# Twenty-four attention and MoE tiles written out, in place of a loop over six

**Profiler page.** The page is one execution under the profiler, slowest core; times in us unless marked ns, Lnnn a source line. Parts: engine busy times, 40 slices in busy tenths (PEclk is TensorE's granted clock), DMA queues, the critical chain, the costliest instruction groups (busy, mean ns, idle before and its releaser), DMA issues.

```text
span 910.2 us, 18995 instructions
## 1 busy us (share of the span) xinstructions
PE 843.0 (93%) x5349; PEld 714.5 (79%) x5350; DVE 456.7 (50%) x1545; ACT 436.1 (48%) x1031; POOL 422.1 (46%) x538
## 2 busy tenths in 40 slices
PE   3999999989999899999999469999999999997995
PEld 2678888969988788988888458888888888876884
DVE  4786677747677477776776543131231312333110
ACT  5665666646566466756665123242332423333221
POOL 4875655545665455566542806161061610627400
PEclk9999999999999999999999779999999999999998
DMA  9742333222233413323104266152161521636110
GB/s 273 202 106 60 95 101 98 72 74 72 71 104 89 103 49 94 80 72 96 46 25 151 101 202 210 45 185 81 40 208 55 184 81 41 207 120 216 46 38 20
DMA packets 39042, 95.82 MB, mean 105 GB/s; under 512 B 5677, under 2 KB 7725, under 8 KB 38960
## 3 DMA queue, kind: packets, MB, share of 16 engines
q1 hardware_dynamic: 30624, 74.62, 28.5%
q0 software_dynamic: 4160, 12.61, 3.6%
q10 hardware_dynamic: 4176, 7.63, 3.1%
HBM read 80.14 MB, written 15.76 MB: 105 GB/s over the span
## 4 chain that ended last, share of the span: by engine, by line
PE 78%; DVE 6%; issue 4%; ACT 3%; POOL 2%; DMA 1%; ACTq 0%; DVEq 0%; POOLq 0%; SPq 0%
PE HB L1448 17%; PE XB L1317 13%; PE HB L1291 13%; PE bank L1469 12%; PE bank L1473 6%; PE bank L1255 3%; PE bank L1458 3%; PE bank L1240 2%; PE bank L1257 2%; PE bank L1241 2%; DVE LTl L939 2%; PE bank L1230 2%; PE HB L1332 2%; PE bank L1231 2%; ACT LTh L670 2%
## 5 line engine op out<-in xcount | busy, mean ns | idle before, releaser
L453 POOL TENSOR_SCALAR prob<-prob,rinv 128x260 f32<-128x260 f32 x192 | 91.0, 486 | 184.9 <-DVE rinv L887 184.9
L1201 DVE TENSOR_TENSOR hTl<-bank,hTh 128x512 fp32r<-128x512 f32 x56 | 38.7, 692 | 184.4 <-ACT hTh L833 180.4
L620 ACT ACTIVATE prob<-prob,nmax 128x260 f32<-128x260 f32 x192 | 96.9, 507 | 70.2 <-DVE nmax L870 70.1
L577 POOL DMA_INDIRECT out<-yr,ids x28 | 28.7, 1025 | 164.6 <-issue 164.3
L828 ACT ACTIVATE hbuf<-HB 128x512 f32<-128x512 f32 x56 | 33.5, 598 | 125.3 <-PE HB L1448 125.3
L870 DVE CUSTOM_DVE_ANT_0 prob<-bank,mask 128x260 f32<-128x260 f32 x192 | 74.9, 425 | 24.4 <-issue 15.8
L553 POOL TENSOR_TENSOR WL<-est,WH 128x1024 fp32r<-128x1024 f32 x32 | 76.5, 2391 | 2.7
L551 POOL TENSOR_SCALAR WH<-est 128x1024 fp32r<-128x1024 f32 x32 | 33.6, 1050 | 88.6 <-DMA est<-w 88.5
L628 ACT COPY pts<-bank 128x512 f32<-128x512 f32 x96 | 55.8, 581 | 31.2 <-PE bank L1241 31.2
L1230 PE MATMUL bank<-KH,qs 128*128 128x260 f32 x192 | 58.9, 326 | 12.8 <-POOL mask L403 10.7
L939 DVE TENSOR_TENSOR LTl<-HB,LTh 128x512 fp32r<-128x512 f32 x48 | 33.1, 689 | 74.8 <-ACT LTh L670 74.7
(11 more groups left out here) (170 smaller groups left out, 2106.5 us busy)
## 6 DMA issues: line engine op xcount, KB each, us to landing
est<-w SPq DMA_DIRECT2D x64, 512.0 KB, 4.3
kraw<-kT SPq DMA_DIRECT2D x48, 264.0 KB, 4.1
qraw<-qT SPq DMA_DIRECT2D x48, 256.0 KB, 5.1
xs<-routed ACTq DMA_DIRECT2D x29, 257.0 KB
vt<-v SPq DMA_DIRECT2D x24, 256.0 KB, 2.7
routed<-padrow SPq DMA_DIRECT2D x8, 257.0 KB, 3.6
wst<-w_in SPq DMA_DIRECT2D x4, 512.0 KB, 7.0
wso<-w_out SPq DMA_DIRECT2D x4, 512.0 KB, 6.9
```

Source lines behind the costliest of these rows:

```text
L453: pool.tensor_scalar(prob[:, h, :], prob[:, h, :], rinv[:, h:h + 1], 1.0, ALU.mult, ALU.mult).then_inc(normed, 1)
L620: act.activation(prob[:, h, :], prob[:, h, :], ACT.Exp, bias=nmax[:, h:h + 1], scale=-1.0, accum_out=esum[:, h, 0:1]).then_inc(exped, 1)
```

**Old kernel.**

| what | value |
|---|---|
| time, median of 3 | 912.52 us |
| time of the profiled execution | 911.86 us |
| its span in the trace | 910.2 us |
| instructions in the trace | 18995 |
| TensorE (PE) busy | 843.0 us, 93% |
| VectorE (DVE) busy | 456.7 us, 50% |
| ScalarE (ACT) busy | 436.1 us, 48% |
| GpSimd (POOL) busy | 422.1 us, 46% |
| chain that ended last | PE 78%, DVE 6%, issue 4%, ACT 3%, POOL 2% |
| queues that load instructions | q8: 34 packets, 0.56 MB; q14: 48 packets, 0.39 MB |

**Reference program.**

```python
# q, k, v: (4, 8, 768, 64); n_sink 4, window 128
scores = q @ k.T / 8, kept where (key < n_sink) or (0 <= query - key < window)
x = softmax(scores) @ v                      # -> x: (3072, 512), 24 tiles of 128 rows

h = x @ w_in                                 # (512, 1024)
solu = h * softmax(h)
x2 = layernorm(solu) * g_ln @ w_out          # (1024, 512)

expert = argmax(x2 @ w_gate)                 # 8 experts
out = gate * (relu(x2 @ w1[expert]) @ w2[expert])   # w1: (8, 512, 1024), w2: (8, 1024, 512)
```

**Modification.** The loops over `Fori` of the first part become Python loops on all five engines, so that every iteration is written out. The tile number is then a Python integer everywhere: counts of semaphore waits and addresses are constants in place of values computed in registers. The waits, their order and the arithmetic stay as they are. In GpSimd's and VectorE's functions of this part, several calls of `stand` (an increment of a semaphore on which nobody waits) go as well.

```diff
-    LOOPS = (NT - 4) // NQ
...
             def load_k(a, par):
 
-                if not isinstance(a, int) or a >= 2:
+                if a >= 2:
                     sp.wait_ge(k_low, a - 1)
                 for half_ in range(2):
                     sp.dma_start(kraw[par][D * half_:D * half_ + D, :, :],
-                                 kT[bass.ds(a, 1), :, :].rearrange("a d (h c) -> (a d) h c", h=H)).then_inc(k_in[par], 16)
+                                 kT[a:a + 1, :, :].rearrange("a d (h c) -> (a d) h c", h=H)).then_inc(k_in[par], 16)
...
-            with sp.Fori(1, NB - 1) as b:
-                load_batch(b, sp.snap(b * NQ), False)
-            load_batch(NB - 1, NT - NQ, True)
+            for b in range(1, NB):
+                load_batch(b, b * NQ, b == NB - 1)
             load_v(NT - 1, 1)
...
             def normalise(a, p):
 
                 pool.wait_ge(inverse, HP * a + p + 1)
-                stand(pool)
...
-            with pool.Fori(0, LOOPS) as u:
-                for j in range(NQ):
-                    iteration(pool.snap(NQ * u + (2 + j)), j % 2, None, True, True, True, (5 + j) % NQ)
-            for t in range(2 + NQ * LOOPS, NT - 2):
+            for t in range(2, NT - 2):
                 iteration(t, t % 2, None, True, True, True, (t + 3) % NQ if t + 3 < NT else None)
...
-                act.wait_ge(k_in[par], 32 * (a // 2 + 1) if isinstance(a, int) else act.snap(32 * (a // 2)) + 32)
+                act.wait_ge(k_in[par], 32 * (a // 2 + 1))
...
-            with dve.Fori(0, LOOPS) as u:
-                for j in range(NQ):
-                    iteration(dve.snap(NQ * u + (2 + j)), j % 2, (4 + j) % NQ, True, True, True, True)
-            for t in range(2 + NQ * LOOPS, NT - 2):
+            for t in range(2, NT - 2):
                 iteration(t, t % 2, (t + 2) % NQ, True, True, True, True)
...
-                    if not isinstance(a, int) or H * a + h >= 2:
+                    if H * a + h >= 2:
                         pe.wait_ge(masked, H * a + h - 1)
...
-            with pe.Fori(0, LOOPS) as u:
-                for j in range(NQ):
-                    iteration(pe.snap(NQ * u + (2 + j)), True, True, True, True, (3 + j) % NQ)
-            for t in range(2 + NQ * LOOPS, NT - 1):
+            for t in range(2, NT - 1):
                 iteration(t, True, True, True, True, (t + 1) % NQ)
```

More of the change, by code:

```diff
@@ L287, in load_q @@
                     sp.dma_start(qraw[par][D * half_:D * half_ + D, :, :],
-                                 qT[bass.ds(a, 1), :, :].rearrange("a d (h c) -> (a d) h c", h=H)).then_inc(q_in[par], 16)
+                                 qT[a:a + 1, :, :].rearrange("a d (h c) -> (a d) h c", h=H)).then_inc(q_in[par], 16)
             def load_kq(a, par):
@@ L294, in load_v @@
             def load_v(a, par):
-                if not isinstance(a, int) or a >= 1:
+                if a >= 1:
                     sp.wait_ge(weighted, HP * a)
-                sp.dma_start(vt[par][:, :], v[bass.ds(a, 1), :, :].rearrange("a p n -> (a p) n")).then_inc(v_in[par], 16)
+                sp.dma_start(vt[par][:, :], v[a:a + 1, :, :].rearrange("a p n -> (a p) n")).then_inc(v_in[par], 16)
             def load_vs(b, first):
@@ L455, in copy_sinks @@
             def copy_sinks(a):
-                if not isinstance(a, int) or a > 0:
+                if a > 0:
                     pool.wait_ge(sink_T, a)
                 pool.wait_ge(normed, H * a + H)
-                stand(pool)
                 for r in range(2):
@@ L497, in iteration @@
             def iteration(t, par, i, att, moe, row, ahead=None):
-                first = isinstance(t, int) and t == -1
-                second = isinstance(t, int) and t == 0
+                first = t == -1
+                second = t == 0
                 if att:
@@ L600, in split_k_high @@
             def split_k_high(a, par, i):
-                act.wait_ge(k_in[par], 32 * (a // 2 + 1) if isinstance(a, int) else act.snap(32 * (a // 2)) + 32)
-                if not isinstance(a, int) or a >= NQ:
+                act.wait_ge(k_in[par], 32 * (a // 2 + 1))
+                if a >= NQ:
                     act.wait_ge(scores, H * (a - NQ + 2))
@@ L609, in split_q_high @@
             def split_q_high(a, par):
-                if not isinstance(a, int) or a >= 2:
+                if a >= 2:
                     act.wait_ge(scores, H * a - H)
-                act.wait_ge(q_in[par], 32 * (a // 2 + 1) if isinstance(a, int) else act.snap(32 * (a // 2)) + 32)
+                act.wait_ge(q_in[par], 32 * (a // 2 + 1))
                 act.copy(qs[par][:, :, :], qraw[par][:, :, :]).then_inc(q_high, 1)
@@ L637, in sink_high @@
             def sink_high(a):
-                act.wait_ge(vs_in, 48 * (a // NQ) + 48 if isinstance(a, int) else act.snap(48 * (a // NQ)) + 48)
-                if isinstance(a, int) and a == 0:
+                act.wait_ge(vs_in, 48 * (a // NQ) + 48)
+                if a == 0:
                     act.wait_ge(dve_const, 4)
@@ L654, in solu_exp @@
                 act.wait_ge(hmax, 3 * t + 3)
-                if isinstance(t, int) and t == 0:
+                if t == 0:
                     act.wait_ge(w_low, DC)
@@ L666, in move_lT @@
                 act.wait_ge(solu_T, 2 * t + j + 1)
-                if j == 0 and (not isinstance(t, int) or t > 0):
+                if j == 0 and t > 0:
                     act.wait_ge(x2_done, t)
@@ L673, in move_row @@
                 act.wait_ge(x2_done, m + 1)
-                if not isinstance(m, int) or m >= 2:
-                    act.wait_ge(row_sent[par], 16 * (m // 2) if isinstance(m, int) else act.snap(16 * (m // 2)))
+                if m >= 2:
+                    act.wait_ge(row_sent[par], 16 * (m // 2))
                 act.copy(xrow[par][:, 0:XH], XB[:, 0, 0:XH]).then_inc(x2_row, 1)
@@ L702, in iteration @@
             def iteration(t, par, i, att, moe, row, ahead=None):
-                first = isinstance(t, int) and t == -1
-                second = isinstance(t, int) and t == 0
-                last = isinstance(t, int) and t == NT - 1
+                first = t == -1
+                second = t == 0
+                last = t == NT - 1
                 if att:
@@ L714, in iteration @@
                 if att:
-                    if isinstance(t, int) and t in (0, 1):
+                    if t in (0, 1):
                         split_k_high(t + 2, par, i)
@@ L747, in iteration @@
                         split_q_high(t + 2, par)
-                    if isinstance(t, int) and t == 1:
+                    if t == 1:
                         act.wait_ge(w_prime, 1)
@@ L775, in _ @@
             iteration(1, 1, 3, True, True, False, 4)
-            with act.Fori(0, LOOPS) as u:
-                for j in range(NQ):
-                    iteration(act.snap(NQ * u + (2 + j)), j % 2, (4 + j) % NQ, True, True, True, (5 + j) % NQ)
-            for t in range(2 + NQ * LOOPS, NT - 2):
+            for t in range(2, NT - 2):
                 iteration(t, t % 2, (t + 2) % NQ, True, True, True, (t + 3) % NQ if t + 3 < NT else None)
@@ L864, in mask_scores @@
                     dve.wait_ge(scores, H * a + h + 1)
-                    if h == 2 * p and (not isinstance(a, int) or a > 0):
+                    if h == 2 * p and a > 0:
                         dve.wait_ge(transposed, HP * (a - 1) + p + 1)
                         dve.wait_ge(sink_copied, SINK_STEPS * a)
-                    stand(dve)
                     dve.tensor_tensor_reduce(out=prob[:, h, :], in0=S[h % 2][:, 0:WIN],
@@ L957, in choose @@
                 dve.wait_ge(lg_step, at + 5)
-                if not isinstance(m, int) or m > 0:
+                if m > 0:
                     dve.wait_ge(ranked, m)
@@ L969, in weigh @@
                 dve.wait_ge(lg_step, at + 7)
-                dve.tensor_copy(xrow[par][:, DM + 1:DM + 2], tokid[:, bass.ds(m, 1)])
+                dve.tensor_copy(xrow[par][:, DM + 1:DM + 2], tokid[:, m:m + 1])
                 dve.reciprocal(xrow[par][:, DM:DM + 1], lgst[:, 27:28]).then_inc(lg_step, 1)
@@ L976, in position @@
                 dve.wait_ge(ranked, m + 1)
-                if not isinstance(m, int) or m >= 2:
-                    dve.wait_ge(row_sent[par], 16 * (m // 2) if isinstance(m, int) else dve.snap(16 * (m // 2)))
+                if m >= 2:
+                    dve.wait_ge(row_sent[par], 16 * (m // 2))
                 dve.tensor_tensor(pw[:, 8:8 + E], XB[:, 0, 512 - E:512], basec[:, :], ALU.add).then_inc(pos_step, 1)
@@ L993, in sink_low @@
             def sink_low(a):
-                dve.wait_ge(vs_high, a // NQ + 1 if isinstance(a, int) else dve.snap(a // NQ) + 1)
+                dve.wait_ge(vs_high, a // NQ + 1)
                 low = slice(SK, 2 * SK)
@@ L1233, in flip @@
             def flip(a, p):
-                if not isinstance(a, int) or HP * a + p > 0:
+                if HP * a + p > 0:
                     pe.wait_ge(pt_out, HP * a + p)
@@ L1247, in pv @@
```

(18 more changed lines are left out.)

**After the run.** New time over old: 0.9825, so faster.

| what | before | after |
|---|---|---|
| time, median of 4 runs each | 913.84 us | 898.22 us (896.25 to 899.31) |
| ratio, 95% interval | | 0.9825 [0.9808, 0.9843] |
| time of the profiled execution | 911.86 us | 898.7 us |
| its span | 910.2 us | 897.0 us |
| instructions in the trace | 18995 | 17128 |

TensorE's waits in the stretch of the earlier trace rows, 90 to 500 us, after the change: total, times, longest.

What follows compares the result with a forecast made beforehand. TensorE was taken to bound the changed stretch, with no slack to absorb the jumps. From 912.5 us, 14.5 us for two jumps came off and 0.5 us for hiccups was added: 898.5 us, range 895.0 to 902.5 us.

Steps and rivals of the forecast that it cites:

- The jumps cost 14.5 us: First part's loop: the two tiles holding jumps back exceed 18.9 us by 7.2 and 7.3 us, all on the path.
- VectorE's stop makes the others wait: Around the jump VectorE stands 3.6 us, so ScalarE, GpSimd and TensorE wait for its masked scores.
- Some matmuls run slowly after a jump: After the jump the stretch's granted clock is 0.83, a mean of 2.4 GHz and its lower level, slowing some matmuls.
- Straight code keeps pace: First tile written out after the loop takes 19.1 us, showing straight code with constant counts, fetched first time, keeps pace.
- The rival, five new stops and 934.0 us: Straight code fetched late during key and query loads: five stops of 7.2 us, 934.0 us; any slower result had chance 0.03.
- Register arithmetic is worth nothing: Removing the loop's register arithmetic for counts gains nothing: the written-out tile takes 19.1 us, no less than a looped tile.
- Half a microsecond for hiccups: Small new hiccups add 0.5 us; everything behind the first part is unchanged and starts earlier by the same amount.

**Why the prediction was right.**

The kernel was forecast at 898.5 us and took 898.22 us, ratio 0.9825 [0.9808, 0.9843]. The main cause of the gain is that the loop's two jumps back are gone, and of them VectorE's above all: each time, VectorE stood twice for over 3 us while new code was brought in, 6.9 us in all at the first jump and 7.0 us at the second, and the two tiles took 7.1 and 7.2 us more than the usual 19.0 us. That the forecast time was hit within 0.3 us is in part luck: it took 14.0 us off 912.5 us, and measured were 15.6 us off 913.84 us.

TensorE and then VectorE at the first jump of the kernel before (start, duration, instruction, idle time before it and what ended it):

```profile
191.37 2.07 PE L1291 MATMUL HB<-WIH,xTh 128*128 128x512 f32 x4 [3.12 <-issue]
193.24 1.70 PE L1291 MATMUL HB<-WIL,xTh 128*128 128x512 f32 x4
194.78 1.09 PE L1291 MATMUL HB<-WIH,xTl 128*128 128x512 f32 x4
196.28 0.39 PE L1230 MATMUL bank<-KH,qs 128*128 128x260 f32 x1 [0.41 <-DVE nmax L870]
...
192.16 0.43 DVE L870 CUSTOM_DVE_ANT_0 prob<-bank,mask 128x260 f32<-128x260 f32 x1 [3.30 <-issue]
196.14 0.08 DVE L870 DVE_READ_ACCUMULATOR2_ANT nmax<- 128x1 f32 x1 [3.56 <-issue]
```

TensorE's own stop of 3.12 us and its slow matmuls were over before VectorE's scores came at 196.14 us: it still waited 0.41 us for them.


- **The jumps cost 14.5 us: held.** The two tiles that held them took 26.1 and 26.2 us, others 18.9 us. After the change they take 19.0 us each, 14.3 us less. With all jumps removed but every count of the four compute engines still computed from registers the kernel took 899.47 us against 912.1 us, so it is the jumps.
- **VectorE's stop makes the others wait: held, but it was two stops.** The prediction named one of 3.6 us; there were 3.30 and 3.56 us at the first jump and 3.60 and 3.38 us at the second. With VectorE's loop alone kept the kernel took 913.1 us, a ratio of 1.0011 [0.9997, 1.0026] to the one with all five. With TensorE's alone it took 902.11 us, and with the loops of ScalarE, GpSimd and SyncE 902.99 us. The two tiles at the jumps were longer by 13.8, 5.1 and 5.6 us, against 14.3 us with all five: the engines stop at the same time, so the costs overlap.
- **Some matmuls run slowly after a jump: held, but this was little of the price.** In the kernel before the slow matmuls ended before VectorE's scores came, as shown above. With VectorE's loop alone TensorE stood 4.35 us, and the clock granted behind it was 0.50 (1.2 GHz) from 196 to 198 us; four matmuls took 2.07 us in place of 1.08 us. Even so that tile was 6.6 us longer for 6.33 us of VectorE's stops, and the second one 7.2 us for 6.44 us. With VectorE's second stop taken away as well TensorE stood 0.9 and 1.4 us at most, the clock stayed at 1.00, and the tiles were longer by 3.0 and 3.5 us. Where nothing covered it, in the kernel with TensorE's loop alone, the low clock cost about 1.6 us: it came at the first jump and not at the second, with tiles of 22.4 and 20.7 us for stops of 2.04 and 1.90 us.
- **Straight code keeps pace: held.** TensorE has no wait for "issue" left between 90 and 500 us, and from 72.1 us on every tile takes 18.9 to 19.1 us. The rival, five new stops and 934.0 us, did not come. The written-out kernel even loads less code, 31 and 31 packets on the two instruction queues in place of 34 and 48. With the jumps gone and the registers kept it is 32 and 42, so writing out did not add packets, and most of the saving is the register instructions and increments that are gone.
- **Register arithmetic is worth nothing: this step missed.** It was argued from one tile behind the loop. But one tile of each pass took 19.5 or 19.6 us (as at 130.1 to 149.7 us) and takes 19.1 us with constants. The whole first part ended 16.8 us earlier: 14.3 us at the jumps, 1.0 us ahead of the loop's tiles, and 1.5 us in the other tiles, nearly all in these three. With registers and no jump, 21 tiles took 400.9 us (72.9 to 473.8 us), with constants 398.3 us (72.1 to 470.4 us). The idle increments of semaphores went together with the registers and were not tried alone; but with registers on VectorE only the slower tiles took 19.5 and 19.6 us, and with registers on TensorE only, VectorE's increments kept, 19.3 us.
- **Half a microsecond for hiccups: too small, in the pair of traces.** The first part ended 16.8 us earlier and the kernel 13.2 us earlier, so 3.6 us went in the second part. TensorE's wait for GpSimd's WL was 8.6 us there in place of 5.1 us, and its waits for the DMA of xs 10.7 us in place of 8.6 us. The wait for WL was 8.6 us as well in the kernel with VectorE's loop alone and its head moved, and 5.2 us in one with no jump and all registers, so it does not follow the jumps. From the last copy to the end these two took 426.6 and 426.3 us, the six other kernels 422.6 to 424.7 us; why was not tried. In this pair of traces it more than cancelled the 2.5 us that the first part gained beyond the jumps.

The Trainium skill, "Runtime: NRT & Kernel Launch", section "Instruction fetch mechanics", says that an engine's code is fetched ahead in order, block by block, and that a taken branch to code outside what is held forces a fetch before execution goes on. The trace agrees: around the first jump, 185 to 200 us, the two instruction queues moved 5 and 2 packets, and in the same stretch of the written-out kernel one each; TensorE stood 3.12 us there and VectorE 3.30 and 3.56 us.

VectorE's second stop depends on where the loop began. With sixteen idle instructions put ahead of the loop it was gone at both jumps, which fits a loop head on the last instructions of a block, whose successor could not be fetched ahead. With VectorE's loop alone one of the queues moved two packets in eight microseconds around the jump either way: without the shift one in each stop, with it one in the only stop and one while VectorE ran. That it is a block's edge is concluded from this one shift; no other shift was run.

**What to carry to other kernels.**

In this kernel a loop's jump back cost TensorE, VectorE and ScalarE a stop of 1.9 to 3.7 us each, and VectorE two of them where its loop head lay badly; look for "issue" idle times that recur once a pass, and compare the length of that tile with the others. The price was what the latest engine lost, not the sum over engines: 14.3 us for all five, 13.8 us for VectorE alone. A low clock behind a stop is paid only where no later engine covers it, about 1.6 us once with TensorE's loop alone. Slack that an engine shows beside such a stop is no evidence that its own stop is free: the loops of ScalarE, GpSimd and SyncE cost 5.6 us once VectorE's was gone.

**What the runs showed of the hardware.**

- One stop at a jump took 3.1 to 3.7 us on TensorE with all loops kept and 1.9 and 2.0 us with its loop alone, 2.9 to 3.6 us on VectorE, and 3.0 and 3.4 us on ScalarE.
- Sixteen instructions more ahead of VectorE's loop took its second stop of 3.6 us away, and made the tile in which they ran 1.7 us longer.
- TensorE came back at 0.50 of its clock after standing 3.7 us (stretch 195 to 199 us, all loops, moved head) and 4.35 us, and with TensorE's loop alone after 2.04 us the granted clock was 0.57 from 190 to 193 us. It stayed at 1.00 after standing 1.90 us at the second jump of that kernel, and after 0.9 and 1.4 us with VectorE's moved loop. But with the loops of ScalarE, GpSimd and SyncE it was 0.50 from 312 to 315 us, behind waits of 0.99 and 0.39 us. So the length of one idle stretch alone did not decide it.
